# Expert pick one tile later, w2 phi for four experts side by side, routing and stores reordered

## The chip, the cores and the metric

The kernel runs on one core of a Trainium2 chip. The metric is device time of one execution in microseconds (us), here the median of three runs. The core has five engines that run their own queues and meet at semaphores: TensorE (PE, matmuls into PSUM banks), VectorE (DVE), ScalarE (ACT), GpSimd (POOL) and SyncE (SP, which here only issues DMAs). All DMAs of the core share 16 DMA engines.

## The reference

Three stages on fp32 data, 3072 tokens of width 512:

```python
# 1: retention, state per (batch, head), 768 steps
state = gamma * state + k_t^T v_t;   y_t = scale * q_t state        # x = y, [3072, 512]
# 2: top-1 mixture, 8 experts, hidden 1024
e = argmax(x @ w_gate); gate = softmax(x @ w_gate)[e] * sigmoid((x @ w_output_gate)[e])
x = gate * relu(x @ w1[e]) @ w2[e]
# 3: soft mixture, 32 slots (4 per expert)
logits = x @ phi
slot_in = softmax(logits, axis=tokens).T @ x;  slot_out = relu(slot_in @ w1'[e]) @ w2'[e]
out = softmax(logits, axis=slots) @ slot_out
```

## The kernel before

**Attention.** 24 tiles (T) of 128 tokens, four batches of six, in a loop on TensorE. A tile is `scores` (L1281), `kv_product` of the next tile (L1306), `q_times_state` (L1292), `x_gates` of the tile before (L1315, which turns x and multiplies it by the gate weights) and `scores_times_v` (L1327). VectorE does `y_keep` (L895, writes xT from PSUM), `state_second` (L874), `masked` (L888), `state_first` (L881) and then a third of a `pick`. GpSimd does `sdec` (L598) and `decay_k` (L588). `q_times_state` of tile i waits for `y_keep(i-1)`.

**Pick.** Every ROUND = 3 tiles one `pick(r_, part)` of three parts finds each token's expert and gate: part 0 sums the gate parts that ScalarE took from PSUM (`lg`, L911) and finds the maximum (`mx`, `lgs`, `cand`, `mw`), part 1 gives the one-hot `hot`, `og8`, `og`, part 2 the gate `g`. In tile i VectorE does part i % 3 of round i // 3 - 1, so part 0 comes in the first tile after a round. ScalarE keeps x (`x_keep`, L674 and L678), takes the exponentials (`pick_exps`) and six tiles later scales a tile of x by its gate and stores it to HBM (`x_store`, L691 and L693, on ScalarE's own DMA queue).

**Routing.** After the last pick: a running count `hsum` (L968), ranks by matmul (L1368, L1369), row and chunk of each token (`rk` to `t`), one-hot tiles `T`, `Tp` (L990, on VectorE), `rows`, 24 matmuls (L1377) that turn them into token numbers `idx`, and GpSimd's gather `gather_x` (L608) of 4 x 108 rows of x, which also waits until every x tile is stored.

**w2 phi.** The logits of stage 3 need w2[e] @ phi for each of 8 experts, so 2 MB of turned w2 per expert is loaded (`load_wT`, L468) into a ring of 16 KB units. Units 4 to 6 are the attention's input buffers until the tiles that use them are done. `w2_parts(e)` (L1352) is 8 matmuls of 32 weight columns by 512, four contraction parts each in its own 32-row group of banks 7 and 6; ScalarE copies both banks to `ah` (`w2_parts_keep`), `w2_sums` (L1358, 8 matmuls) adds the four groups and turns them, ScalarE keeps the result (`w2_phi_keep`). The next expert's parts wait for that. Experts 0 to 3 (`ROUTED`) stand between attention and the first h tile, 4 to 7 inside chunk 0.

**Chunks.** Chunk i (`MAIN` = 8, one per expert) is turned (`x_turn`, L1402), split in high and low parts, and multiplied by w1 in 8 `h_tile`s of 12 matmuls (L1387 to L1389); `rows_turn`, `logit_parts` and the slot softmax of the chunk before lie between them. A last stage does the slots' two products and the output. Order on each engine is the order of the program text.

## Time and profile before

| | us |
|---|---|
| three runs | 502.06, 503.71, 507.62 (median 503.71) |
| profiled execution, its own time | 504.26 |
| its span in the trace | 502.3 |
| attention, start to end of the last x_gates | 0 to 117.9 |
| first h tile of chunk 0 starts | 158.2 |
| first h tile of chunk 1 starts | 201.5 |
| TensorE busy | 440.8 |

Times in the trace count from the start of the span. A stretch of the program is short where TensorE has work and long where it waits; the table's two middle steps, 40.3 us and 43.3 us, are where the change works, apart from the attention loop itself.

### The profile page before, as it was taken

Reading aid. Unit: us, or ns where it says so; the run is one execution under the profiler, and the core shown is the slowest. Engines: PE = TensorE matmul, PEld = TensorE weight load, DVE = VectorE, ACT = ScalarE, POOL = GpSimd, SP = SyncE. Lnnn points to the kernel's source line nnn. Section 1 sums busy time; section 2 is a strip of 40 time slices with the busy share of each in tenths; the row PEclk is TensorE's granted clock in tenths of the full one; section 3 lists DMA queues with packets and bytes.
Section 4 is the critical chain, followed back from the end, with each engine's and each line's share of the span. In section 5 each row is a group of like instructions: output and inputs, shape, how many; then the busy total and the mean of one; then the engine's idle time right before and its main releaser. Section 6 shows DMA issues by size and latency. Waiting matters only on the chain.

```text
span 502.3 us, 13209 instructions
## 1 busy us (share of the span) xinstructions
PE 440.8 (88%) x5735; PEld 344.3 (69%) x5735; DVE 220.8 (44%) x465; ACT 172.3 (34%) x344; POOL 118.6 (24%) x120
## 2 busy tenths in 40 slices
PE   1769888884788999999999999999999999679981
PEld 1668778783537787887889878888788786224561
DVE  1345878774624023344454434454344533326242
ACT  1012333345323244435444343444443432102041
POOL 3323434310134003403433034231340220310000
PEclk9978999999576999999999999999999999689995
DMA  8955999999548664657838668387561656989988
GB/s 312 412 183 211 304 338 335 365 402 389 209 133 329 230 245 161 223 195 238 293 98 300 228 205 289 111 286 264 179 194 42 222 176 240 384 320 422 423 287 293
DMA packets 30569, 131.51 MB, mean 262 GB/s; under 512 B 4224, under 2 KB 11136, under 8 KB 22080
## 3 DMA queue, kind: packets, MB, share of 16 engines
q1 hardware_dynamic: 22896, 116.72, 63.8%
q0 software_dynamic: 4176, 7.93, 5.2%
q10 hardware_dynamic: 3456, 6.29, 3.3%
q8 instruction: 29, 0.48, 0.4%
q14 instruction: 12, 0.10, 0.1%
HBM read 117.63 MB, written 13.29 MB: 261 GB/s over the span
## 4 chain that ended last, share of the span: by engine, by line
PE 83%; DVE 4%; issue 4%; ACT 4%; DMA 2%; POOL 1%; ACTq 0%; SPq 0%; DVEq 0%; POOLq 0%
PE sbank L1387 11%; PE sbank L1389 10%; PE sbank L1388 10%; PE xbank L1315 6%; PE ybank L1449 6%; PE xbank L1492 3%; PE xbank L1358 3%; PE ybank L1474 3%; PE xbank L1352 3%; PE sbank L1613 3%; PE ybank L1580 3%; PE ybank L1292 3%; PE ybank L1327 2%; PE xbank L1429 2%; PE sbank L1281 2%
## 5 line engine op out<-in xcount | busy, mean ns | idle before, releaser
L1387 PE MATMUL sbank<-xT_hi,w_hi 128*128 128x432 f32 x256 | 98.0, 383 | 1.3 <-DVE xT_lo L1025 1.3
L1389 PE MATMUL sbank<-xT_hi,w_lo 128*128 128x432 f32 x256 | 92.6, 362 | 0.0
L1388 PE MATMUL sbank<-xT_lo,w_hi 128*128 128x432 f32 x256 | 92.4, 361 | 0.0
L720 ACT ACTIVATE hT<-sbank 128x432 f32<-128x432 f32 x64 | 34.0, 531 | 112.3 <-PE sbank L1389 112.3
L866 DVE TENSOR_TENSOR w_lo<-w_raw,w_hi 128x1024 fp32r<-128x1024 f32 x32 | 39.4, 1236 | 71.4 <-ACT w_hi L668 71.4
L615 POOL DMA_INDIRECT slot_logits<-lcur,logit_row_of_row x32 | 42.2, 1319 | 101.2 <-DVE lcur L1047 93.9
L608 POOL DMA_INDIRECT xg<-x_rows,token_of_row x32 | 34.5, 1078 | 121.6 <-PE ybank L1402 107.2
L1387 PEld LDWEIGHTS sbank<-xT_hi,w_hi 128*128 128x128 f32 x256 | 48.9, 191 | 12.6 <-issue 9.1
L1389 PEld LDWEIGHTS sbank<-xT_hi,w_lo 128*128 128x128 f32 x256 | 48.8, 191 | 2.3
L1388 PEld LDWEIGHTS sbank<-xT_lo,w_hi 128*128 128x128 f32 x256 | 49.1, 192 | 1.7
L674 ACT ACTIVATE xraw<-xbank 128x512 f32<-128x512 f32 x24 | 14.3, 597 | 84.0 <-PE xbank L1315 84.0
L1315 PE MATMUL xbank<-ident_and_gates,xT 128*128 128x144 f32 x200 | 33.8, 316 | 0.9 <-DVE xT L895 0.9
L668 ACT ACTIVATE w_hi<-w_raw 128x1024 fp32r<-128x1024 f32 x32 | 33.6, 1050 | 0.0
L1449 PEld LDWEIGHTS ybank<-const,hT 128*108 128x108 f32 x256 | 28.1, 131 | 6.4 <-issue 5.8
L1449 PE MATMUL ybank<-const,hT 128*108 128x128 f32 x256 | 32.1, 273 | 0.0
L1025 DVE TENSOR_TENSOR xT_lo<-ybank,xT_hi 128x432 fp32r<-128x432 f32 x32 | 17.3, 600 | 30.0 <-ACT xT_hi L715 30.0
L1315 PEld LDWEIGHTS xbank<-ident_and_gates,xT 128*128 128x128 f32 x200 | 28.2, 204 | 2.8 <-issue 1.0
L588 POOL TENSOR_TENSOR k_decayed<-qkv,const 128x512 f32<-128x512 f32 x24 | 25.1, 1044 | 18.2 <-DMA qkv<-in_qkv 11.6
L1306 PE MATMUL sbank<-qkv,k_decayed 64*64 64x64 f32 x800 | 18.8, 232 | 11.5 <-POOL k_decayed L588 7.0
L1030 DVE COPY h_rows<-ybank 108x512 f32<-108x512 f32 x32 | 22.0, 688 | 6.3 <-PE ybank L1449 6.1
L598 POOL TENSOR_TENSOR state_decayed<-state_second,const 128x256 f32<-128x256 f32 x20 | 12.3, 616 | 49.6 <-DVE state_second L874 38.4
L1281 PE MATMUL sbank<-qkv 64*64 64x64 f32 x768 | 17.3, 227 | 7.5 <-issue 3.8
(163 smaller groups left out, 634.1 us busy)
## 6 DMA issues: line engine op xcount, KB each, us to landing
units<-in_v SPq DMA_DIRECT2D x24, 1024.0 KB, 8.5
qkv<-in_qkv SPq DMA_DIRECT2D x23, 1024.0 KB, 8.0
units<-in_w2t SPq DMA_DIRECT2D x8, 2048.0 KB, 11.4
w_raw<-in_w SPq DMA_DIRECT2D x32, 512.0 KB, 4.2
w<-in_w SPq DMA_DIRECT2D x8, 2048.0 KB, 11.3
x_rows<-xraw ACTq DMA_DIRECT2D x24, 256.0 KB, 8.1
out<-orow SPq DMA_DIRECT2D x12, 512.0 KB, 5.3
units<-in_v SPq DMA_DIRECT2D x8, 512.0 KB, 4.4
```

The costliest lines, as they stand in the source:

```text
L588: pool.tensor_tensor(kdec[i % 2][:, :].rearrange("p (h d) -> p h d", d=HD), kv[i % NB][:, 0, :].rearrange("p (h d) -> p h d", d=HD), bc(co ...
L608: pool.indirect_dma_start(xg[0:SUB, s, :], None, x_d, bass.IndirectOffsetOnAxis(ap=at, axis=0)).then_inc(s_xg[s], 16)
L615: pool.indirect_dma_start(lt_d, bass.IndirectOffsetOnAxis(ap=at, axis=0), lcur[0:SUB, s, 0:SLOTS], None).then_inc(s_ltst, 16)
L668: act.activation(piece_of(w1_hi, p), piece_of(w1_raw, p), ACT.Copy).then_inc(s_hi1, 1)
L720: act.activation(hT[:, m, :], bank[OUT[m % 2]][:, 0:TC], ACT.Relu).then_inc(s_hT, 1)
L866: dve.tensor_tensor(piece_of(w1_lo, p), piece_of(w1_raw, p), piece_of(w1_hi, p).bitcast(F32), ALU.subtract).then_inc(s_lo1, 1)
L1281: mm = pe.matmul(sbank[x_, n, at:at + HALF], qk[c][h_, 1, a_, x_], qk[c][h_, 0, a_, x_], start=True, stop=True)
L1315: mm = pe.matmul(xbank[:, a_ // 2, a_ % 2 * GW:(a_ % 2 + 1) * GW], xT[c % 2][:, a_, :], gw144[:, a_, :], start=True, stop=True)
L1387: pe.matmul(out, wh, xh, start=first_, stop=False)
L1388: pe.matmul(out, wh, xl, start=False, stop=False)
L1389: return pe.matmul(out, wl, xh, start=False, stop=last_)
L1449: mm = pe.transpose(bank[TURN_BANK[s]][0:SUB, n_ * P:(n_ + 1) * P], hT[:, 4 * half + n_, s * SUB:(s + 1) * SUB], ident)
```

## The change

- `pick` runs one tile later: tile i does part (i - 1) % 3 of round (i - 1) // 3 - 1. `mw` moves from part 0 to part 1. Part 2 of round 6 comes after the last tile.
- `hsum` is computed right behind the last `hot`, inside the last pick.
- The bf16 constants are made by ScalarE at the start and in tile 3, not after the last store. `Tp` moves from VectorE to ScalarE.
- x has 12 buffers (NX), not 8. The last six x tiles are only scaled by ScalarE, and SyncE stores them, behind `load_wT(2)` and `load_wT(3)`, which are issued before the end of attention: units 5 and 4 come free with tiles 21 and 23.
- `load_wT(4)` is issued before the wait for the gather.
- w2 phi is done for four experts at once (GROUP): 32 matmuls with one expert per 32-row group, summed over the four contraction parts in PSUM, then two `w2_turn`s of four 128 x 128 transposes. The first half of group 0 stands behind the rank matmuls and ahead of the token-number matmuls; its second half is split around the first two `x_turn`s; its turns stand behind h tile 0. Group 1 stands behind h tiles 6 and 7.

```diff
             for p in range(1, NP):
                 load_w1(0, p)
+            sp.wait_ge(s_av, T - 2)
+            load_wT(2)
+            sp.wait_ge(s_kvd, T + 1)
+            load_wT(3)
+            for i in range(T - 2 * ROUND, T):
+                sp.wait_ge(s_gd, i + 1)
+                sp.dma_start(x_d.rearrange("(i p) m -> i p m", p=P)[i + 1], xraw[i % NX][:, :]).then_inc(s_xst[i % NX], 16)
             sp.wait_ge(s_av, T)
-            for e_ in range(2, ROUTED):
-                load_wT(e_)
+            load_wT(4)
             for s in range(NS):
                 sp.wait_ge(s_xg[s], 16)
-            load_wT(ROUTED)
-            load_wT(ROUTED + 1)
+            load_wT(5)
...
-                r_ = i // ROUND - 1
+                r_ = (i - 1) // ROUND - 1
                 if r_ >= 0:
-                    pick(r_, i % ROUND)
+                    pick(r_, (i - 1) % ROUND)
             y_keep(T - 1)
+            pick(T // ROUND - 2, 2)
...
-            def w2_parts(e_):
-                pe.wait_ge(s_wT[e_], 16)
-                if e_ > 0:
-                    pe.wait_ge(s_wp, e_)
-                for half in range(2):
-                    for k in range(KT):
-                        g_ = slice(k * SLOTS, (k + 1) * SLOTS)
+            def w2_parts(g_, half, ks):
+                for k in ks:
+                    for e_ in range(GROUP):
+                        if half == 0 and k == 0:
+                            pe.wait_ge(s_wT[GROUP * g_ + e_], 16)
                         at = k * FF + half * 512
-                        mm = pe.matmul(bank[7 - half][g_, :], phi[:, k, :], WT_AT[e_][:, at:at + 512], start=True, stop=True)
-                mm.then_inc(s_wr, 1)
+                        mm = pe.matmul(bank[7 - half][e_ * SLOTS:(e_ + 1) * SLOTS, :], phi[:, k, :], WT_AT[GROUP * g_ + e_][:, at:at + 512],
+                                       start=(k == 0), stop=(k == KT - 1))
+                if ks[-1] == KT - 1:
+                    mm.then_inc(s_wr, 1)
 
-            def w2_sums(e_):
-                pe.wait_ge(s_wk, 2 * (e_ + 1))
-                for m in range(FT):
-                    mm = pe.matmul(bank[7][:, m * SLOTS:(m + 1) * SLOTS], ah[:, m * P:(m + 1) * P], slotsum[:, 0:SLOTS], start=True, stop=True)
+            def w2_turn(g_, half):
+                pe.wait_ge(s_wk, 2 * g_ + half + 1)
+                for m in range(4):
+                    at = (4 * half + m) * P
+                    mm = pe.transpose(bank[7 - half][:, m * P:(m + 1) * P], ah[:, at:at + P], ident)
                 mm.then_inc(s_ws, 1)
...
-            w2_parts(0)
             pe.wait_ge(s_c16, 1)
             pe.wait_ge(s_r, routed("hsum"))
...
-            w2_sums(0)
-            w2_parts(1)
+            w2_parts(0, 0, range(KT))
             pe.wait_ge(s_rpool, 1)
+            pe.wait_ge(s_ract, 1)
...
-            w2_sums(1)
-            for e_ in range(2, ROUTED):
-                w2_parts(e_)
-                w2_sums(e_)
+            w2_parts(0, 1, range(2))
...
                 if s == 2:
+                    w2_parts(0, 1, range(2, KT))
                     pe.wait_ge(s_r, routed("load"))
                 x_turn(0, s)
...
                 if not c:
-                    w2_sums(6)
+                    pe.wait_ge(s_wp, 2)
+                    w2_parts(1, 0, range(KT))
...
-                    w2_parts(7)
+                    w2_parts(1, 1, range(KT))
+                    w2_turn(1, 0)
                     rows_turn(i, 1, 0)
                     rows_turn(i, 1, 1)
-                    w2_sums(7)
+                    w2_turn(1, 1)
+                    pe.wait_ge(s_wp, 4)
                     logit_parts(i)
```

On VectorE, in the attention, the first two tiles of a round stand in this order before (xT is `y_keep`, gate_logits is `lg`, expert_from_end is `mw`):

```order
L881 TENSOR_TENSOR state_first_92<-sbank,state_decayed 128x256
L911 TENSOR_REDUCE gate_logits<-gate_parts 128x48
L913 TENSOR_REDUCE mx<-gate_logits 128x3
L915 TENSOR_TENSOR lgs<-gate_logits,mx 128x24
L917 SCALAR_TENSOR_TENSOR cand<-lgs,const 128x24
L920 TENSOR_REDUCE expert_from_end<-cand 128x3
L895 TENSOR_TENSOR xT_137<-ybank,yscale 128x4x2x64
```

and the tile that holds part 1 in the changed kernel stands like this:

```order
L887 TENSOR_TENSOR state_first_91<-sbank,state_decayed 128x256
L939 TENSOR_REDUCE expert_from_end<-cand 128x3
L941 TENSOR_TENSOR hot<-cand,expert_from_end 128x3x8
L945 TENSOR_TENSOR og_128<-gate_logits,hot 128x24
L947 TENSOR_REDUCE og<-og_128 128x3
L901 TENSOR_TENSOR xT_137<-ybank,yscale 128x4x2x64
```

Part 0 is one instruction shorter and one tile later; part 1 is one instruction longer.

On TensorE, from the last `x_gates` to the first h tile, before (units is the turned w2, p_times_h is `ah`, tile_cols and rows_hot are the routing's one-hot tiles, xg the gathered rows):

```order
L1315 MATMUL xbank<-ident_and_gates,xT_138 128x144 x4
L1352 MATMUL xbank<-units,phi 32x512 x8
L1368 MATMUL sbank<-hot,const_100 128x192
L1369 MATMUL sbank<-hot_upto,const_100 128x192
L1370 MATMUL sbank<-hot_upto,const_100 128x8
L1358 MATMUL xbank<-const,p_times_h 128x32 x8
L1352 MATMUL xbank<-units,phi 32x512 x8
L1377 MATMUL ybank<-tile_cols,rows_hot 108x64 x24
L1358 MATMUL xbank<-const,p_times_h 128x32 x8
```

and in the changed kernel, whole:

```order
L1327 MATMUL xbank<-ident_and_gates,xT_138 128x144 x4
L1380 MATMUL sbank<-hot,const_100 128x192
L1381 MATMUL sbank<-hot_upto,const_100 128x192
L1382 MATMUL sbank<-hot_upto,const_100 128x8
L1362 MATMUL xbank<-units,phi 32x512 x16
L1389 MATMUL ybank<-tile_cols,rows_hot 108x64 x24
L1362 MATMUL xbank<-units,phi 32x512 x8
L1411 MATMUL ybank<-const,xg 128x108 x8
L1362 MATMUL xbank<-units,phi 32x512 x8
L1411 MATMUL ybank<-const,xg 128x108 x8
L1396 MATMUL sbank<-xT_hi,w_hi 128x432
```

Before, two experts' loads are used ahead of the token-number matmuls; now all four are, and the four 8-matmul sums are gone from here.

On SyncE's queue, behind the attention's inputs, the changed kernel has (units is `load_wT`, w_raw is `load_w1`):

```order
L473 DMA units<-in_w2t 128x4096
L467 DMA w_raw<-in_w 128x1024
L473 DMA units<-in_w2t 128x4096
L467 DMA w_raw<-in_w 128x1024 x3
L473 DMA units<-in_w2t 128x4096 x2
L498 DMA x_rows<-xraw_110 128x512
L498 DMA x_rows<-xraw_111 128x512
```

Four more x stores follow, and then `load_wT(4)` and `load_wT(5)`. Before, the four loads of the experts 2 to 5 follow the w_raw rows directly and no store stands on this queue.

## Rows read from the trace of the kernel before

**Rows 1.** The page: the span, and busy time by engine.

```profile
span 502.3 us, 13209 instructions
PE 440.8 (88%) x5735; PEld 344.3 (69%) x5735; DVE 220.8 (44%) x465; ACT 172.3 (34%) x344; POOL 118.6 (24%) x120
```

**Rows 2.** Chain that ended last, 60 to 64 us: start, length, what.

```profile
61.32 0.51 DVE gate_logits L911
...
62.59 0.69 DVE xT L895
...
63.42 0.69 PE ybank L1292 x32
```

**Rows 3.** Waits of all engines: total, times, longest.

```profile
PE ybank L1292 <- DVE xT L895: 7.7, 6, 1.3
```

**Rows 4.** Timeline of VectorE, 53 to 58 us: start, length, line, [idle before].

```profile
53.10 0.75 DVE L923 TENSOR_TENSOR hot<-cand,expert_from_end 128x24 bf16<-128x24 f32 x1
...
54.42 0.69 DVE L895 TENSOR_TENSOR xT<-ybank,yscale 128x512 f32<-128x512 f32 x1
...
56.52 0.42 DVE L881 TENSOR_TENSOR state_first<-sbank,state_decayed 128x256 f32<-128x256 f32 x1
...
57.06 0.45 DVE L932 TENSOR_SCALAR esum<-esum 128x3 f32<-128x3 f32 x1
...
57.84 0.68 DVE L895 TENSOR_TENSOR xT<-ybank,yscale 128x512 f32<-128x512 f32 x1
```

**Rows 5.** Timeline of GpSimd in the same tile.

```profile
56.45 1.04 POOL L588 TENSOR_TENSOR k_decayed<-qkv,const 128x512 f32<-128x512 f32 x1
```

**Rows 6.** Timeline of TensorE, 127 to 158 us.

```profile
127.31 0.34 PE L1368 MATMUL sbank<-hot,const 128*128 128x192 bf16 x1 [6.44 <-ACT const L710]
...
132.46 3.64 PE L1352 MATMUL xbank<-units,phi 128*32 128x512 f32 x16 [0.56 <-ACT w_phi L741]
136.03 1.82 PE L1377 MATMUL ybank<-tile_cols,rows_hot 128*108 128x64 bf16 x24
...
153.93 3.01 PE L1402 MATMUL ybank<-const,xg 108*128 108x108 f32 x16
158.20 0.73 PE L1387 MATMUL sbank<-xT_hi,w_hi 128*128 128x432 f32 x1 [1.26 <-DVE xT_lo L1025]
```

**Rows 7.** Timeline of GpSimd: the first gather.

```profile
139.41 1.20 POOL L608 DMA_INDIRECT xg<-x_rows,token_of_row  x1 [7.14 <-DVE more L1015]
```

**Rows 8.** Busy time in windows: PE, PEld, DVE, ACT, POOL, PEclk, DMA share, GB/s.

```profile
96.00:131.00 35.00, 23.63 (x728) 20.19 (x720) 21.22 (x65) 14.89 (x36) 4.28 (x7) 0.89 1.00 394
...
158.20:165.90 7.70, 7.70 (x28) 6.88 (x28) 3.35 (x3) 0.53 (x1) 3.88 (x2) 0.60 0.47 146
```

**Rows 9.** SyncE's timeline: the four w2 loads issued from the attention's end.

```profile
115.87 32.10 SPq L468 DMA_DIRECT2D units<-in_w2t  x4
```

**Rows 10.** Last attention input load, issued at 92.6: time to landing.

```profile
DMA to landing us min/median/max: 7.9/7.9/7.9
```

**Rows 11.** The last x store, issued at 126.2 on ScalarE's queue.

```profile
DMA to landing us min/median/max: 7.8/7.8/7.8
```

**Rows 12.** Expert 3's w2 load, issued at 116.2: time to landing.

```profile
DMA to landing us min/median/max: 14.4/14.4/14.4
```

**Rows 13.** The last two w1 pieces of chunk 0, issued at 95.3 and 95.8.

```profile
DMA to landing us min/median/max: 21.8/22.5/23.2
```

**Rows 14.** Gathers 0 and 1 of chunk 0, issued at 139.4 and 140.9.

```profile
DMA to landing us min/median/max: 3.6/3.6/3.6
```

**Rows 15.** Timeline of TensorE in chunk 0.

```profile
165.88 1.92 PE L1352 MATMUL xbank<-units,phi 128*32 128x512 f32 x16
...
170.19 1.87 PE L1358 MATMUL xbank<-const,p_times_h 128*128 128x32 f32 x16
...
201.53 0.46 PE L1387 MATMUL sbank<-xT_hi,w_hi 128*128 128x432 f32 x1
```

**Rows 16.** Expert 6's w2 load, issued at 166.3 behind a w1 piece.

```profile
DMA to landing us min/median/max: 9.6/9.6/9.6
```

More of the change, by code:

```diff
@@ L80 @@
 ROUTE = ["hsum", "t4", "rk", "k", "qi", "qf", "far", "r", "t",
-         "T", "Tp", "rows0", "rows1", "rows2", "idp", "idx", "lrow0", "pad0", "load",
+         "T", "rows0", "rows1", "rows2", "idp", "idx", "lrow0", "pad0", "load",
          "pad", "dump", "lrow", "more", "nmore", "n"]
@@ L223, in program @@
         lgp = put("gate_parts", [2 * ROUND, KT, 16], at=r)
-        xraw = [put(f"xraw{i}", [D], at=r) for i in range(NX)]
+        xraw = [put(f"xraw{i}", [D], at=r) for i in range(NX - NS)]
         mx = put("mx", [T], at=r)
@@ L257, in program @@
         assert r[0] <= x_area + 8 * KT * TC
+        r = [x_area + 8 * KT * TC]
+        xraw += [put(f"xraw{NX - NS + i}", [D], at=r) for i in range(NS)]
+        assert r[0] <= h_area
         r = [x_area]
@@ L399, in program @@
                 for u in [q01[:, :]] + [in_unit(n) for n in (2, 3, 4, 5, 6, 7, 0)] for half in range(2)]
-        WT_AT = [in_unit(n) for n in (2, 3, 4, 5, 6, 7, 3, 4)]
+        WT_AT = [in_unit(n) for n in (2, 3, 5, 4, 6, 7, 3, 5)]
         OUT_BANKS = ((0, 1), (6, 7))
@@ L698, in _ @@
                     x_store(i - 2 * ROUND)
-                if i % ROUND == 1 and i > ROUND:
+                if i % ROUND == 2 and i > ROUND:
                     pick_exps(i // ROUND - 1)
                 x_keep(i)
-            for i in range(T - 2 * ROUND, T - ROUND):
-                x_store(i)
-            pick_exps(T // ROUND - 1)
-            for i in range(T - ROUND, T):
-                x_store(i)
-            act.activation(const16[:, 2 * P + T:], const[:, C_IOTA:C_IOTA + P], ACT.Copy)
-            act.wait_ge(s_rest, 16)
-            act.activation(const16[:, 0:2 * P + T], const[:, C_TRI:C_TRI + 2 * P + T], ACT.Copy).then_inc(s_c16, 1)
+                if i == ROUND:
+                    act.wait_ge(s_rest, 16)
+                    act.activation(const16[:, 0:2 * P + T], const[:, C_TRI:C_TRI + 2 * P + T], ACT.Copy).then_inc(s_c16, 1)
+            x_scale(T - 6)
+            x_scale(T - 5)
+            pick_exps(T // ROUND - 1)
+            for i in range(T - 4, T):
+                x_scale(i)
             def x_high(i, s):
@@ L746, in slot_exp @@
                 act.activation(alpha, mold, ACT.Exp, bias=negm).then_inc(s_al, 1)
-            w2_parts_keep(0)
-            w2_phi_keep(0)
-            for e_ in range(1, ROUTED):
-                w1_high(0, e_ - 1)
-                w2_parts_keep(e_)
-                w2_phi_keep(e_)
-            w1_high(0, NP - 1)
+            w1_high(0, 0)
+            act.wait_ge(s_r, routed("T"))
+            act.activation(tcols[:, :, 0, :], tcols[:, :, 2, :], ACT.Copy, scale=const[:, C_P:C_P + 1]).then_inc(s_ract, 1)
+            w1_high(0, 1)
+            w2_parts_keep(0, 0)
+            w1_high(0, 2)
             for s in range(NS):
                 x_high(0, s)
+            w2_parts_keep(0, 1)
+            w1_high(0, 3)
             for i in range(MAIN):
@@ L786, in _ @@
                 rows_keep(i, 0, 2)
-                if not c:
-                    w2_parts_keep(6)
                 h_keep(i, 6)
                 if not c:
-                    w2_phi_keep(6)
+                    w2_parts_keep(1, 0)
                 if nxt:
@@ L895, in y_keep, with did, need, hot_upto @@
                 dve.tensor_tensor(by_bank(xT[i % 2]), ybank[:, :, 0:P].rearrange("p b (j t) -> p b j t", t=HALF), by_bank(yscale), ALU.mult).then_inc(s_y, 1)
+            def did(name, ins):
+                ins.then_inc(s_r, 1)
+            def need(name):
+                dve.wait_ge(s_r, routed(name))
+            def hot_upto():
+                flat = lambda t: t[:, :, :].rearrange("p e j -> p (e j)")
+                dve.wait_ge(s_rest, 16)
+                dve.wait_ge(s_pk, picked("hot", T // ROUND - 1))
+                did("hsum", dve.tensor_tensor_scan(flat(hsum), const[:, C_RST:C_RST + NE * T], flat(hot), 0.0, ALU.mult, ALU.add))
             def pick(r_, part):
@@ L966, in _ @@
             flat = lambda t: t[:, :, :].rearrange("p e j -> p (e j)")
-            dve.wait_ge(s_pk, picked("hot", T // ROUND - 1))
-            did("hsum", dve.tensor_tensor_scan(flat(hsum), const[:, C_RST:C_RST + NE * T], flat(hot), 0.0, ALU.mult, ALU.add))
             did("t4", dve.tensor_scalar(t4[:, :], mw[:, :], -NS / 64, NE * NS / 64, ALU.mult, ALU.add))
@@ L1073, in _ @@
             w1_low(0, 0)
+            w1_low(0, 1)
             for s in range(NS):
                 x_low(0, s)
-            for p in range(1, NP):
+            for p in range(2, NP):
                 w1_low(0, p)
@@ L1506, in _ @@
                     logits(i - 1)
+                else:
+                    w2_turn(0, 0)
+                    w2_turn(0, 1)
                 h_tile(i, 1)
@@ L1509, in _ @@
                     logits_turn(i - 1)
-                else:
-                    w2_parts(4)
                 h_tile(i, 2)
-                if not c:
-                    w2_sums(4)
                 h_tile(i, 3)
@@ L1517, in _ @@
                     p_turn(i - 1)
-                else:
-                    w2_parts(5)
                 h_tile(i, 4)
@@ L1529, in _ @@
                     rows_turn(i, 0, s)
-                if not c:
-                    w2_parts(6)
                 h_tile(i, 6)
                 if not c:
-                    w2_sums(6)
+                    pe.wait_ge(s_wp, 2)
+                    w2_parts(1, 0, range(KT))
                 if i + 1 < MAIN:
```

61 lines of the change are left out of this document (26 added, 35 removed).

## The prediction, made before the changed kernel was run

> **What bounds the kernel now.** I read the page first: TensorE is busy 440.8 of 502.3 us [rows 1], so time is won where TensorE waits or does work that can go. Three places are touched.
>
> In the attention loop the chain of waits runs, once in three tiles, from the gate parts on ScalarE to `lg` on VectorE at 61.32, and on through the pick to `y_keep` at 62.59 and `q_times_state` at 63.42 [rows 2]: part 0 waits for gate parts that were multiplied in this very tile, and `y_keep` is queued behind it. TensorE idles 7.7 us so, six times, up to 1.3 us each [rows 3].
>
> Between attention and chunk 0, from 117.9 to 158.2, TensorE does little and at the lower of its two clock levels: 8 matmuls of `w2_parts` take 3.64 us at 132.5 and 1.92 us (1.85 without overlap) at 165.9, where the granted clock is full again [rows 6, 15]. First it waits 6.44 us for the bf16 constants [rows 6]. The reader should see that two things meet here: the chain to the gather at 139.4 [rows 7], and the DMAs, which run at a share of 1.00 and 394 GB/s from 96 to 131 [rows 8].
>
> In chunk 0 (158.2 to 201.5) TensorE hardly idles; there only work can be saved.
>
> **The pick a tile later.** `y_keep` to `y_keep` is 3.42 us in a tile without stall, 54.42 to 57.84 [rows 4], and about 1.3 us more in a stalled one, six times [rows 3]. Late by a tile, part 0 finds its gate parts ready. But VectorE has only 57.84 - 56.86, 0.98 us, behind `state_first` (56.52, whose next instruction could start 0.34 later). Part 0 without `mw` is the chain from 61.32 to 62.59 less that instruction, about 1.1 us: 0.1 late, and in tiles 4, 10, 16, 22 not late, because these have no `state_first`. Part 1 gets longer by `mw`, 0.2 us. `hot` took 0.75 us at 53.10 [rows 4], because it stands behind GpSimd's `decay_k` (1.04 us, rows of the next tile [rows 5]); `mw` runs inside that wait, so `og` ends about 0.15 late. With seven parts 1 and three parts 0 late: 6 x 1.3 - 7 x 0.15 - 3 x 0.1, a gain of 6.5 us by the end of attention, and of 4.6 us at the last input load, which comes after four of the six stalls (4 x 1.34 - 0.8). Parts 2 keep their length and their inputs, since ScalarE's exponentials move with them. Twelve x buffers cost nothing: ScalarE waited for none.
>
> **The loads.** The 6.5 us are not won one for one, as the DMAs are full. Before, the last input was issued at 92.6 and landed 7.9 us later at 100.5 [rows 10]; the last x store was issued at 126.2 and landed 7.8 us later at 134.1 [rows 11]. Between these the same bytes move in both kernels (four w2 loads, four w1 pieces, the last 13 stores), without a pause worth naming. So in the changed kernel the last of them lands 4.6 us earlier, at 129.5, however early it is issued. The order changes: six stores of 256 KB now stand behind expert 3's load, 1.57 MB at 394 GB/s [rows 8], 4.0 us. Expert 3's w2 lands at 129.5 - 4.0 = 125.5, against 116.2 + 14.4 = 130.6 before [rows 12].
>
> The Trainium skill ("DMA: Bandwidth & Descriptors", Queues, rings and completion order) has each DMA engine take turns between the queues of the issuing engines, packet by packet. By that rule the stores on ScalarE's own queue took bandwidth from expert 3's load, and moving them behind it is worth what they took. The trace agrees only in part, since the last stores landed after that load (134.1 against 130.6); if none of their bytes had been ahead of it, the load would land at 126.1 rather than 125.5.
>
> **Routing and the way to the first h tile.** The constants are early and `hsum` follows `hot`, so the rank matmuls run some 3 us behind the last `x_gates`, not 9.4. `rk` to `rows` follow on VectorE, shorter by `Tp`; all that is done by about 123. It no longer sets the end: the token-number matmuls now stand behind `w2_parts(0, 0)`, and this waits for experts 2 and 3. Of its 16 matmuls 13 stand behind the last load: 13/8 x 3.64 = 5.9 us at the lower clock [rows 6], to 131.4. I take the lower clock since TensorE idles before it, as it did in the trace before the rank matmuls (6.44 us [rows 6]) and had the lower clock behind them. Then:
> - 24 token-number matmuls 1.82 [rows 6]: 133.2
> - to the first gather, as from 137.85 to 139.41 [rows 6, 7], 1.56: 134.8. The stores have landed at 129.5 and don't hold it. That edit costs nothing, and only here does the wait of GpSimd change.
> - gather 1 lands 1.5 + 3.6 = 5.1 later [rows 14]: 139.9
> - `x_turn` of it 3.01 / 4 = 0.75 [rows 6]: 140.7
> - the last 8 of group 0's parts, cold again after the wait, 3.64: 144.3
> - `x_turn` 2 and 3, 1.5: 145.8; xT_hi and xT_lo, 1.26 [rows 6]: **147.1**, against 158.2.
>
> That is 11.1 us. `load_wT(4)` now runs beside the gather; it starts at 129.5 and needs about 5 us, so it meets only the first piece, which is not the last one waited for. `w1_high` and `Tp` on ScalarE lie in the wait for the loads.
>
> **Chunk 0.** Four sums of 1.70 (1.87 with overlap [rows 15]) go, 6.8; four turns of 4 transposes come, and 16 records of such transposes take about as long as 16 of the sums, so 4 x 0.87 = 3.5. Parts stay 32 matmuls. Saved 3.3 us. Added waits: `logit_parts(0)` now waits for the copies of both halves of group 1, about 0.6 us more than before. Expert 7's load is a second: it is needed at h tile 6, and is issued behind h tile 3. From h tile 1's end (call it 0) the w1 piece and expert 6 land by 0.4 + 9.6 = 10.0 [rows 16], another w1 piece at 11.2, expert 7 5 us on at 16.2; TensorE gets there with five h tiles of 2.55 and 1.75 of row turns, at 14.5. So 1.7 us of wait, between 0 and 3. Last, the first two h tiles took 7.7 us at a clock of 0.60 [rows 8] and take 5.1 at full clock; before them now stand 3.64 us of dense parts, so I give back half of the 2.6: 1.3. Sum: 3.3 - 0.6 - 1.7 + 1.3 = **2.3 us**.
>
> The Trainium skill ("TensorE: Matmul & The Clock Gate", HAM oscillation — how this bites in real kernels) says that bursts between waits for DMA each start cold again. By it the 1.3 us would not come back, as the gather's wait stands before the parts, and the time would be 1.3 us longer. The clock of 0.60 agrees with it for the old order [rows 8]; the new one isn't in this trace.
>
> From chunk 1 on nothing is changed, and the loads are issued by TensorE's progress.
>
> **Sum.** 504.26 (the profiled execution's own time, 2.0 above its span) - 11.1 - 2.3 = 490.9; that execution is 0.55 above the median of the three runs, so **490.3 us**.
>
> **Rivals.**
> - *The stores, not expert 3's load, hold the gather.* If the load lands well before the stores and the clock holds, the gather starts about a microsecond behind 129.5, 4.3 us before my 134.8, and the parts before `x_turn` 2 may run at 1.85, not 3.64: 490.3 - 4.3 - 1.8, 484 to 486. For it: an earlier issue of both loads. Against it: the share of 1.00 [rows 8].
> - *The pick gains nothing.* VectorE has 0.98 us for 1.1 [rows 4], and GpSimd's `decay_k` can cost it more [rows 5]; or the attention's inputs, at 12% more rate, come late. Then the stall only changes place, the 4.6 us at the loads go, and the time is 495.
> - *Slower.* `w2_parts(0, 0)` stands ahead of the token-number matmuls and the gather, so each microsecond that expert 3's load comes later costs one. The new way from that load to the first h tile is 147.1 - 125.5 = 21.6 us; with the 2.3 of chunk 0 it breaks even at a landing of 138.9. The longest landing of the trace is 23.2 us [rows 13]. From an issue near the old one, 115.9 [rows 9], that gives 139.1, 504; issued at about 107, as the semaphores now allow, 130. To be 1% slower it must land at 144.
>
> **Chances.** Forecast as worked out (486 to 494) 0.72; stores hold the gather (484 to 486) 0.12; pick gains nothing (495 to 498) 0.13; slower or level through the load 0.03. The range goes from the lowest of these, less 1 us for the spread of a median of three, to the upper end of the third, **483 to 498**. A measurement of this kernel tells about 1%, 5 us, from no change. Faster by over 1% is all below 498.7, 0.95; within 1% 0.03; slower 0.02.
>
> **What the new profile would show.** Tile to tile 3.4 to 3.6 us without the six stalls; if `q_times_state` still waits for xT by 1 us in every third tile, the pick step was wrong. The last `x_gates` ending near 111.4. A long idle time of TensorE before `w2_parts(0, 0)`, ended by a DMA at about 125.5; if it ends at 120, the loads' step is wrong. The gather at 134.8, the first h tile at 147, `h_tile(1, 0)` at 188, and the same 300.8 us from there to the end. The prediction fails if a later stage gives the time back, for instance if the slot stage waits for its weights instead.

## The result and the profile after

The changed kernel takes 484.92 us (median of five, 483.48 to 487.95), the kernel before 502.82 in the same comparison (five runs, 500.71 to 507.62). The ratio is 0.9655, 95% interval 0.961 to 0.970, some 17 us. The forecast was 490.3 with a range of 483 to 498: the time lies in it, 5.4 us below the value. It lies also just below the 486 to 494 that the forecast's own mechanism was given, and in the 484 to 486 of a rival whose mechanism did not occur; the section on the prediction says how it got there. Executions that lie over 1.5% above the quickest of the same kernel are left out of the ratios here and below, but not out of the medians.

The profiled execution took 487.95 us with a span of 486.1, against 504.26 and 502.3. It is the slowest of the five, so a part of the difference to the median is its own. By landmarks of the two traces:

| us in the trace | before | after | gained in this step |
|---|---|---|---|
| last attention input landed | 100.5 | 95.8 | 4.7 |
| last x_gates ends | 117.9 | 111.1 | (6.8) |
| expert 3's w2 landed | 130.7 | 124.7 | |
| first gather | 139.4 | 132.95 | |
| first h tile of chunk 0 | 158.2 | 146.5 | 11.7 so far |
| first h tile of chunk 1 | 201.5 | 183.3 | 6.5 |
| last logit parts of chunk 7 | 422.4 | 404.15 | 0.0 |
| end | 502.3 | 486.1 | -2.0 |

First the page of the changed kernel, the answer to [rows 1]:

```profile
span 486.1 us, 12961 instructions
PE 426.6 (88%) x5623; PEld 327.8 (67%) x5623; DVE 220.3 (45%) x464; ACT 166.3 (34%) x329; POOL 119.2 (25%) x120
```

TensorE has 14.2 us less busy time and only 2.0 less idle time. By stretches of the two traces: attention is as busy as before and idles 6.5 us less; from there to the first h tile TensorE is busy 7.7 us less (27.1 to 19.4) and idles 2.8 more; in chunk 0 it is busy 7.9 us less (42.9 to 35.0) and idles 1.4 more; in the last stage it is busy 1.8 us more.

The waits of all engines of the changed kernel (total, times, longest), against [rows 3]:

```profile
PE ybank L1304 <- DVE xT L901: 1.0, 3, 0.3
...
PE xbank L1362 <- DMA units<-in_w2t: 7.4, 3, 3.5
...
PE xbank L1438 <- ACT w_phi L753: 0.8, 1, 0.8
```

The 7.7 us for `y_keep` have become 1.0; the other rows are the new waits, for the w2 loads and for the copies of group 1.

VectorE's timeline in a tile with part 1, to be read beside [rows 4, 5]:

```profile
53.19 0.69 DVE L901 TENSOR_TENSOR xT<-ybank,yscale 128x512 f32<-128x512 f32 x1 [0.20 <-PE ybank L1339]
...
55.29 0.42 DVE L887 TENSOR_TENSOR state_first<-sbank,state_decayed 128x256 f32<-128x256 f32 x1
55.63 0.17 DVE L939 TENSOR_REDUCE expert_from_end<-cand 128x3 f32<-128x24 f32 x1
55.84 0.56 DVE L941 TENSOR_TENSOR hot<-cand,expert_from_end 128x24 bf16<-128x24 f32 x1
...
56.75 0.68 DVE L901 TENSOR_TENSOR xT<-ybank,yscale 128x512 f32<-128x512 f32 x1
```

From `y_keep` to `y_keep` it is 3.56 us, 0.14 more than the 3.42 of an undisturbed tile. `hot` got shorter, from 0.75 to 0.56, by about the time that `mw` now takes ahead of it.

TensorE's timeline from attention to the first h tile, against [rows 6]:

```profile
109.87 1.22 PE L1327 MATMUL xbank<-ident_and_gates,xT 128*128 128x144 f32 x8 [0.91 <-DVE xT L901]
114.32 0.24 PE L1380 MATMUL sbank<-hot,const 128*128 128x192 bf16 x1 [3.23 <-DVE hot_upto L913]
...
120.00 1.91 PE L1362 MATMUL xbank<-units,phi 128*32 128x512 f32 x2 [3.49 <-DMA units<-in_w2t]
124.78 5.30 PE L1362 MATMUL xbank<-units,phi 128*32 128x512 f32 x26 [2.87 <-DMA units<-in_w2t]
130.00 1.39 PE L1389 MATMUL ybank<-tile_cols,rows_hot 128*108 128x64 bf16 x24
131.32 1.92 PE L1362 MATMUL xbank<-units,phi 128*32 128x512 f32 x16
136.59 0.59 PE L1411 MATMUL ybank<-const,xg 108*128 108x108 f32 x4 [3.35 <-DMA xg<-x_rows,token_of_row]
139.04 0.98 PE L1411 MATMUL ybank<-const,xg 108*128 108x108 f32 x4 [1.86 <-DMA xg<-x_rows,token_of_row]
139.95 3.64 PE L1362 MATMUL xbank<-units,phi 128*32 128x512 f32 x16
143.53 1.70 PE L1411 MATMUL ybank<-const,xg 108*128 108x108 f32 x8
146.49 0.46 PE L1396 MATMUL sbank<-xT_hi,w_hi 128*128 128x432 f32 x1 [1.26 <-DVE xT_lo L1036]
```

Each part of the forecast's chain can be read off: the 13 matmuls behind the last load (x26), the token numbers behind them, one half of the remaining parts at full clock (1.92) and one at the lower (3.64). GpSimd's first gather, the answer to [rows 7]:

```profile
132.95 1.20 POOL L615 DMA_INDIRECT xg<-x_rows,token_of_row  x1 [12.64 <-DVE more L1026]
```

The times to landing of expert 3's w2 (issued at 106.55), against [rows 12], and of the last x store (issued at 117.2), against [rows 11]:

```profile
DMA to landing us min/median/max: 18.2/18.2/18.2
...
DMA to landing us min/median/max: 11.4/11.4/11.4
```

So the load lands at 124.7 and the stores by 128.6. Both are issued earlier and take longer.

The busy windows of chunk 0, its first two h tiles, and the last stage (PE, PEld, DVE, ACT, POOL, PEclk, DMA share, GB/s), against [rows 8]:

```profile
146.50:183.30 36.80, 35.00 (x233) 25.99 (x233) 8.88 (x11) 13.41 (x24) 5.78 (x5) 1.00 0.70 266
146.50:151.60 5.10, 5.10 (x30) 4.90 (x31) 2.21 (x2) 1.26 (x2) 1.77 (x1) 1.00 0.74 274
404.10:486.10 82.00, 61.47 (x564) 31.42 (x556) 28.63 (x59) 15.05 (x36) 6.37 (x6) 0.82 0.90 348
```

The chunk starts at full clock, where it had 0.60 for its first 7.7 us before.

### The profile page after: what moved, and what is told of

The parts are those of the page before. It is cut to its first block, busy times and chain, and to the rows that moved or that the text cites. A ratio compares the mean times of both kernels' runs of the same rounds, so it can differ in the third digit from the quotient of the medians.

```text
span 486.1 us, 12961 instructions
## 1 busy us (share of the span) xinstructions
PE 426.6 (88%) x5623; PEld 327.8 (67%) x5623; DVE 220.3 (45%) x464; ACT 166.3 (34%) x329; POOL 119.2 (25%) x120
## 4 chain that ended last, share of the span: by engine, by line
PE 74%; DMA 11%; issue 7%; DVE 3%; POOL 3%; ACT 1%; SPq 0%; POOLq 0%; DVEq 0%; ACTq 0%
PE sbank L1396 11%; PE sbank L1398 10%; PE sbank L1397 10%; DMA units<-in_w2t 6%; PE ybank L1458 6%; PE xbank L1501 3%; PE ybank L1483 3%; PE sbank L1619 3%; PE xbank L1362 3%; PE xbank L1327 3%; PE ybank L1586 3%; PE ybank L1411 3%; DMA qkv<-in_qkv 2%; PE xbank L1438 2%; POOL k_decayed L595 2%
## 5 line engine op out<-in xcount | busy, mean ns | idle before, releaser
L1396 PE MATMUL sbank<-xT_hi,w_hi 128*128 128x432 f32 x256 | 96.4, 377 | 1.3 <-DVE xT_lo L1036 1.3
L1398 PE MATMUL sbank<-xT_hi,w_lo 128*128 128x432 f32 x256 | 91.6, 358 | 0.0
L1397 PE MATMUL sbank<-xT_lo,w_hi 128*128 128x432 f32 x256 | 91.3, 357 | 0.0
L622 POOL DMA_INDIRECT slot_logits<-lcur,logit_row_of_row x32 | 42.2, 1318 | 102.2 <-DVE lcur L1058 94.9
L1362 PE MATMUL xbank<-units,phi 128*32 128x512 f32 x128 | 23.0, 733 | 7.4 <-DMA units<-in_w2t 7.4
```

Source lines behind the costliest of these rows:

```text
L622: pool.indirect_dma_start(lt_d, bass.IndirectOffsetOnAxis(ap=at, axis=0), lcur[0:SUB, s, 0:SLOTS], None).then_inc(s_ltst, 16)
L1362: mm = pe.matmul(bank[7 - half][e_ * SLOTS:(e_ + 1) * SLOTS, :], phi[:, k, :], WT_AT[GROUP * g_ + e_][:, at:at + 512], start=(k == 0), sto ...
L1396: pe.matmul(out, wh, xh, start=first_, stop=False)
L1397: pe.matmul(out, wh, xl, start=False, stop=False)
L1398: return pe.matmul(out, wl, xh, start=False, stop=last_)
```

## The experiments

All times are medians; ratios are to the kernel before on the same chip. "Changed" stands for the changed kernel. The first four rows come from one chip, the next four from a second and the last four from a third; the changed kernel was timed on the first of them, so for the other eight the ratios are the better comparison.

| run | us | ratio, 95% | runs |
|---|---|---|---|
| changed, again | 485.2 | 0.9644 (0.9595 to 0.9693) | 6 |
| pick in its old tile | 489.9 | 0.9731 (0.9683 to 0.9779) | 6 |
| token-number matmuls first | 482.2 | 0.9563 (0.9517 to 0.9610) | 6 |
| w2 loads issued late | 486.4 | 0.9655 (0.9607 to 0.9703) | 6 |
| w2 phi per expert | 491.0 | 0.9788 (0.9757 to 0.9819) | 6 |
| last stores on ScalarE's queue | 487.9 | 0.9724 (0.9694 to 0.9754) | 5 |
| constants and count late | 484.5 | 0.9652 (0.9622 to 0.9681) | 5 |
| before, with the later pick alone | 500.8 (495.0 for the three executions in the ratio) | 0.9843 (0.9802 to 0.9884) | 7 |
| last parts behind h tile 0 | 490.0 | 0.9753 (0.9710 to 0.9795) | 6 |
| tokens first, stores ahead of expert 3 | 481.8 | 0.9578 (0.9541 to 0.9615) | 8 |
| the same, second half in the chunk | 484.2 | 0.9617 (0.9571 to 0.9662) | 6 |
| 8 x buffers | 484.3 | 0.9632 (0.9593 to 0.9670) | 7 |

### The changed kernel again

> The changed kernel once more, unedited, so that the other kernels of this call have it on the same chip. Every theory expects 485 us (480 to 490), a ratio near 0.9655 to the kernel before.

It took 485.2 us (484.0 to 489.0). Its first h tile starts at 144.1, not 146.5: the start of attention alone moves by 1 to 2 us between executions, so landmarks of different traces are compared below from the landing of the last input, and the times by medians.

### The pick in its old tile

```diff
-                r_ = (i - 1) // ROUND - 1
+                r_ = i // ROUND - 1
                 if r_ >= 0:
-                    pick(r_, (i - 1) % ROUND)
+                    pick(r_, i % ROUND)
             y_keep(T - 1)
-            pick(T // ROUND - 2, 2)
```

`mw` goes back to part 0 and `pick_exps` to i % 3 == 1.

> The changed kernel with the pick in its old tile again (part i % 3 of round i // 3 - 1 in tile i, mw in part 0). Theory: attention gets 6.8 us longer, but only the 4.7 us by which the last input load landed earlier count, as the loads bind behind it: 4.7 us slower than the changed kernel, expert 3's w2 lands near 129.4. Rival one: attention's end binds, 6.8 us or more. Rival two: the pick's place is hidden behind other waits, 0 us.

Measured: 489.9 us, 4.7 more than the changed kernel on the same chip. The row of waits is the old one again:

```profile
PE ybank L1303 <- DVE xT L901: 7.7, 6, 1.3
```

Attention ends at 117.0, 7.1 us later than in the changed kernel's second trace (109.9), but expert 3's w2 lands at 128.4 against 122.7, 5.7 later, and these two executions are 5.85 us apart (490.53 and 484.68). So the time moved with the landing and not with attention's end. The first rival expected 6.8 or more; its 492 lies at the upper edge of the runs (489.0 to 492.4), so time and landing together speak for the theory, if not by a wide margin.

### Token-number matmuls first

```diff
-            w2_parts(0, 0, range(KT))
             pe.wait_ge(s_rpool, 1)
             pe.wait_ge(s_ract, 1)
             ... 24 matmuls ...
             mm.then_inc(s_rp, 1)
+            w2_parts(0, 0, range(KT))
             w2_parts(0, 1, range(2))
```

> The changed kernel with the 24 token-number matmuls ahead of w2_parts(0, 0). Theory: the wait for expert 3's w2 (124.7) no longer stands before the gather, which then starts behind the last x store, 128.6, so near 129.5 and not 132.95; the first h tile comes 3.4 us earlier (143.1), and if the clock is still full when gather 1 lands, 1.8 more. So 3.4 us faster than the changed kernel, up to 5.2. Rival: something else paces the gather or the x_turns (TensorE's own work of group 0), under 1 us.

Measured: 482.2 us, 3.0 less than the changed kernel; its slowest run (483.7) is quicker than that kernel's quickest (484.0). TensorE and GpSimd of this run:

```profile
119.91 2.83 PE L1388 MATMUL ybank<-tile_cols,rows_hot 128*108 128x64 bf16 x24 [5.58 <-POOL tile_cols L626]
...
135.85 3.64 PE L1362 MATMUL xbank<-units,phi 128*32 128x512 f32 x16
...
141.87 0.47 PE L1396 MATMUL sbank<-xT_hi,w_hi 128*128 128x432 f32 x1 [1.41 <-DVE xT_lo L1036]
```

```profile
129.84 1.21 POOL L615 DMA_INDIRECT xg<-x_rows,token_of_row  x1 [9.98 <-issue]
```

The token numbers are ready at 122.7 and the gather starts at 129.84, behind the last store (128.6). The in-order wait for expert 3's load cost the changed kernel these 3 us. The clock was at the lower level when gather 1 landed (3.64), so the extra 1.8 us did not come.

### w2 loads issued late

```diff
-            sp.wait_ge(s_av, T - 2)
-            load_wT(2)
-            sp.wait_ge(s_kvd, T + 1)
-            load_wT(3)
+            sp.wait_ge(s_av, T)
+            load_wT(2)
+            load_wT(3)
```

> The changed kernel with both early w2 loads (experts 2 and 3) issued only at the end of attention, near 109, in place of 102.2 and 106.6, still ahead of the six x stores. Theory: the DMAs are full, the loads before these land until 114.2, so a later issue changes nothing: within 1 us of the changed kernel, and expert 3 lands at 124.7 plus up to 1. Rival: the issue time counts, and it lands 2.4 to 6.8 us later, with as much more time.

Measured: 486.4 us, 1.2 more, with ratios of 0.9655 and 0.9644, so not to be told apart. The two loads, issued at 108.3 and 108.7, took

```profile
DMA to landing us min/median/max: 10.9/13.2/15.4
```

so expert 3 lands at 124.0, 29.6 us behind the last input, against 28.9 and 28.5 in the two traces of the changed kernel. Issued 3 us later, it lands about 1 us later: the queue in front sets the landing.

### w2 phi per expert

The `w2_parts`, `w2_sums` and their copies of the kernel before replace the grouped ones, at their old places; all else stays changed.

> The changed kernel with w2 phi one expert at a time again, as in the kernel before (parts, sums, four in front of chunk 0 and four in it); pick, loads, stores, constants and routing as changed. Theory: the two forms trade. In front of chunk 0 the old form doesn't wait for expert 3's load ahead of the token-number matmuls, the gather starts behind the stores near 129.5, and TensorE's own four experts at the lower clock end near 139.3, so the first h tile starts near 143.6, 2.9 us earlier than in the changed kernel; chunk 0 then takes 43.3 and not 36.8 us. Sum: 3.6 us slower than the changed kernel. Rival: the side-by-side form carries most of the gain, 8 us slower or more.

Measured: 491.0 us, 5.8 more by medians and some 7 by the ratios. It lies between theory (3.6) and rival (8), by the ratios nearer to the rival. The chunk cost what was expected (42.2 us, clock 0.96):

```profile
144.20:186.40 42.20, 41.81 (x280) 32.57 (x280) 8.81 (x11) 15.17 (x29) 6.78 (x6) 0.96 0.62 219
```

against 36.5 to 36.8. But the first h tile came at 144.2, as in the changed kernel (144.1) and not 2.9 earlier. TensorE's row shows where that went:

```profile
116.98 3.46 PE L1380 MATMUL xbank<-const,p_times_h 128*128 128x32 f32 x16 [3.53 <-ACT p_times_h L751]
```

The sums of expert 0 wait for its copies, which are queued on ScalarE behind the six scalings. The gather did start early, at 129.3, but TensorE was still in its own chain of parts, copies and sums. Of the parts that were undone one at a time grouping is the largest, and nearly all of it is chunk 0 (5.4 to 5.7 us).

### Last stores on ScalarE's queue

```diff
-            for i in range(T - 2 * ROUND, T):
-                sp.wait_ge(s_gd, i + 1)
-                sp.dma_start(x_d..., xraw[i % NX][:, :])
...
-                x_scale(i)
+                x_store(i)
```

> The changed kernel with the last six x stores issued by ScalarE on its own queue again. By turns between the queues a part of their 1.57 MB goes ahead of expert 3's w2, so it lands up to 3.8 us later than 124.7, I expect 2.3, and the time is as much longer. Rival: order between queues doesn't matter, 0 us; or the scalings, each 0.45 us further apart, count on top.

Measured: 487.9 us, 2.7 more by medians; the ratio is 0.9724 (from 0.9694) against 0.9644 (up to 0.9693) and 0.9655 (up to 0.970), so the intervals touch and the loss is barely clear of the spread. The expected 2.3 is not far off, but what was to cause it did not happen. Expert 3's w2 lands at 124.6, 29.2 us behind the last input, 0.3 to 0.7 later than before the edit, not 2.3. The last store, issued at 118.6, needs

```profile
DMA to landing us min/median/max: 14.1/14.1/14.1
```

and lands at 132.7. The gather starts 1.3 us later:

```profile
133.97 2.03 POOL L612 DMA_INDIRECT xg<-x_rows,token_of_row  x1 [13.98 <-DVE chunk_count L1028]
```

The row names VectorE's last routing instruction, which ended 0.2 us before; 1.3 us is also what lay between the last store and the gather in the run with the token numbers first (128.6 and 129.84), so either can be what it waited for. Without the stores in front of it on SyncE, `load_wT(4)` is issued at 108.7 and not 117.6, and lands at 130.1, ahead of the last store; in the changed kernel it lands at 133.4, behind it. My reading is that SyncE's order is worth something because it keeps expert 4's load behind the stores, not because it keeps the stores behind expert 3's. No run holds that load back alone, so this is not shown. In this trace the first h tile comes 50.8 us behind the last input, against 50.7 and 49.9, so at most 1 us of the 2.7 is seen there; the rest I can't place.

### Constants and count late

```diff
-            act.wait_ge(s_const, 16)
-            act.activation(const16[:, 2 * P + T:], ...)
             for i in range(T):
...
+            act.activation(const16[:, 2 * P + T:], ...)      # behind the last x_scale
...
-                    if r_ == T // ROUND - 1:
-                        hot_upto()
```

> The changed kernel with the bf16 constants made by ScalarE only behind the last scaling, and the running count behind the whole last pick. Theory: the rank matmuls come some 5 us later (119 and not 114.3) and the rows near 127, but TensorE is in w2_parts(0, 0) behind expert 3's load until 130.0: 0 us, within 1. Rival: the routing chain still sets the gather, 3 to 5 us slower.

Measured: 484.5 us, ratio 0.9652: no difference. The wait for the constants is back and costs nothing:

```profile
116.01 0.32 PE L1377 MATMUL sbank<-hot,const 128*128 128x192 bf16 x1 [6.34 <-ACT const L719]
...
122.85 5.32 PE L1359 MATMUL xbank<-units,phi 128*32 128x512 f32 x26 [3.00 <-DMA units<-in_w2t]
```

It ends 6.8 us before the load that TensorE waits for next. In the kernel before no load stood behind the constants, and there the wait did lie on the chain that ended last. But the constants themselves were little of it. ScalarE scaled six tiles and issued their stores until 126.57, then made the constants, then the copies that expert 0's sums wait for:

```profile
126.83 0.42 ACT L710 ACTIVATE const<-const 128x280 bf16<-128x280 f32 x1
127.16 0.58 ACT L736 ACTIVATE p_times_h<-xbank 128x512 f32<-128x512 f32 x1
127.63 0.59 ACT L737 ACTIVATE p_times_h<-xbank 128x512 f32<-128x512 f32 x1
```

Both constants took 0.6 us (126.61 to 127.25), so by these rows early constants alone would have brought the sums there about 0.6 us forward, not 6.4. That is an estimate; no run has the kernel before with early constants.

### The kernel before with the later pick alone

> The kernel before with the later pick alone (part i - 1, mw in part 1, 12 x buffers). Theory: behind attention TensorE's own chain binds there, not a load, so the 6.8 us of attention come through whole: 6.8 us faster than the kernel before (ratio 0.9865), where undoing the same edit in the changed kernel cost 4.7. Rival: the DMAs bind here too, 4.7 us.

The ratio is 0.9843 (0.9802 to 0.9884), 5.8 to 9.9 us, which would be the whole of attention's gain. But it rests on three executions (493.3 to 496.3); four others took 500.8 to 502.3, and the median of all seven, 500.8, is only 1.2 us below the kernel before. So this run does not decide between 6.8 and 4.7. The profiled execution is one of the four. Its attention ends at 111.65, but it has TensorE's lower clock from 118 to 149 throughout:

```profile
118.00:149.00 31.00, 24.48 (x123) 15.04 (x123) 10.14 (x24) 9.30 (x17) 5.66 (x5) 0.50 0.60 224
```

where the kernel before had a mean of 0.72 from 118 to 154. Its first h tile comes 59.8 us behind the last input, against 57.7: 2.1 us of what the pick had won were lost again on the way. The old order alternates 3.6 us of dense parts with sums and waits there, and in these two traces not the same bursts were granted the full clock. How often that happens, two sets of runs can't say.

### Last parts behind h tile 0

```diff
                 if s == 2:
-                    w2_parts(0, 1, range(2, KT))
...
                 else:
+                    w2_parts(0, 1, range(2, KT))
                     w2_turn(0, 0)
```

`w2_turn(0, 1)` moves with it, from ahead of h tile 1 to behind it, here and in the last variant of the next section.

> The changed kernel with the last 8 matmuls of group 0's parts moved from between x_turn 1 and 2 to behind h tile 0. It asks what the dense parts right ahead of the h tiles are worth through the clock. Theory: the first h tile comes 3.6 us earlier, near 142.9, but at the lower clock, so the first two h tiles take 7.7 and not 5.1 us (2.6 lost), and the parts cost 1.85 in the chunk: 0.8 us slower than the changed kernel. Rival: the clock doesn't hang on it, and it is 1.8 us faster.

Measured: 490.0 us, ratio 0.9753, about 5 us slower. TensorE of this run:

```profile
141.37 0.95 PE L1411 MATMUL ybank<-const,xg 108*128 108x108 f32 x4 [0.61 <-DMA xg<-x_rows,token_of_row]
142.96 0.98 PE L1411 MATMUL ybank<-const,xg 108*128 108x108 f32 x4 [0.64 <-DMA xg<-x_rows,token_of_row]
145.21 0.73 PE L1396 MATMUL sbank<-xT_hi,w_hi 128*128 128x432 f32 x1 [1.26 <-DVE xT_lo L1036]
```

and its chunk 0:

```profile
145.20:185.70 40.50, 39.39 (x248) 27.98 (x248) 8.99 (x11) 14.11 (x25) 4.62 (x5) 0.93 0.70 263
```

The clock behaves as the theory had it: 0.93 in the chunk, with 40.5 us for 36.8. What I missed is that the parts stood in a wait that exists anyway. Gathers 2 and 3 land at 141.4 and 142.9, so the first h tile, 49.6 us behind the last input against 50.7 and 49.9, comes 0.3 to 1.1 us earlier, and not 3.6. In this kernel work in the wait for the gather was nearly free, and with it the h tiles started at full clock.

### Stores ahead of expert 3, and the second half in the chunk

The first has the token-number matmuls ahead of `w2_parts(0, 0)` and `load_wT(3)` behind the six stores; the second also has all of `w2_parts(0, 1)` behind h tile 0.

> The kernel with the token-number matmuls ahead of w2_parts(0, 0), and also with the six x stores ahead of expert 3's w2 on SyncE's queue. Theory: the stores land near 125 in place of 128.6 and the gather starts near 126; expert 3 lands near 128.6, parts of group 0 follow without a wait for the gather, and the first h tile starts at 141: 0.9 us faster than with the matmuls moved alone, 3.9 us faster than the changed kernel (481). Rival: each microsecond that expert 3's load is later is paid, and it is 4 us slower than with the matmuls moved alone (486).

> As the one with the stores ahead of expert 3's load, and with the whole second half of group 0's parts behind h tile 0. Theory: the first h tile starts 3.7 us earlier (137.3) with the clock full from the parts before, and the chunk gets 3.7 us longer; the waits for the gather that stood between go: 480 to 481. Rival: the x_turns stand alone in the gather's wait, the h tiles start at the lower clock, 2.6 us worse, 483.

Measured: 481.8 and 484.2 us. The first equals the version with the matmuls moved alone (482.2). Its stores land at 121.8 and its gather starts at 123.6, 6.3 us earlier, but TensorE is held by the load, which lands at 127.95:

```profile
128.00 8.28 PE L1362 MATMUL xbank<-units,phi 128*32 128x512 f32 x42 [4.11 <-DMA units<-in_w2t]
136.21 0.96 PE L1411 MATMUL ybank<-const,xg 108*128 108x108 f32 x8
```

and gather 1, issued at 125.1, lands at 135.7, among the two loads of 2 MB: 10.6 us, where gathers issued behind the stores and loads took 3.5 to 4.5. What the gather won, the load lost. The second starts its h tiles at 139.0, 3.1 us earlier from the last input's landing than the first (43.9 and 47.0), where the theory had 3.7, but at the lower clock:

```profile
139.00:143.50 4.50, 4.50 (x12) 3.80 (x12) 1.07 (x1) 0.00 (x0) 2.64 (x3) 0.50 0.95 371
```

Its chunk 0 takes 42.4 us. The rival had the mechanism and nearly the size (483), the theory had neither.

### 8 x buffers

```diff
-NB, NX = CH, 12
+NB, NX = CH, 8
```

> The changed kernel with 8 x buffers and not 12. The keep of tile 21 (at 105.0) then waits for the store of tile 13, which landed at 106.7 in the changed kernel. Theory: attention ends up to 1.7 us later, but the loads behind it bind: within 1 us of the changed kernel. Rival: the wait passes through x_gates into the end of attention and on to the time, 2 us slower.

Measured: 484.3 us, ratio 0.9632: no difference, though ScalarE now waits for stores in attention, and TensorE once for ScalarE by 1.4 us. In the profiled execution, the slowest of the seven (489.4), attention ends at 113.2 and not at 109.9 to 111.1; how much of that is the buffers' doing is not shown. ScalarE's waits over the whole span:

```profile
ACT xraw L681 <- DMA x_rows<-xraw: 21.7, 10, 2.8
```

## Why the prediction was right, and where it was off

- **The pick a tile later.** Right in mechanism and size: attention ends 6.8 us earlier (6.5 said), the last input lands 4.7 earlier (4.6), part 1 makes its tile 0.14 longer (0.15). Undoing it costs 4.7 us, against the rival by which it gains nothing. That the first two meet so closely is in part luck: in the second trace of the changed kernel they are 8.1 and 6.3.
- **The loads.** Right: expert 3 lands at 124.7 (125.5 said), the stores at 128.6 (129.5). That the time follows the landing and not attention's end is seen in the run with the pick in its old tile; whether the same edit was worth more in the kernel before is not shown. The Trainium skill's turns between queues ("DMA: Bandwidth & Descriptors", Queues, rings and completion order) were weighed on expert 3's load, and there they mattered little: with the stores on the other queue expert 3 was late by at most 0.7 us. In that run expert 4's load ran beside the stores instead, and these landed 4.5 us later behind the last input (37.3 against 32.8); that the one caused the other is argued, not shown.
- **To the first h tile.** 146.5 against 147.1. The 13 matmuls took 5.3 and not 5.9, and the token numbers 1.4 and not 1.8, as the clock came back at 128.2 in the middle; the prediction had the lower clock for the whole of this stretch, which cost it 1.0 us. The landing was 0.8 earlier. Against that, gather 1 took 6.05 us from the start of the gather, and not 5.1. That the routing chain is hidden is shown by the run with late constants.
- **Chunk 0: the step that was mis-sized.** The term "2.3 us" measured 6.5. Its sizes were off, all to the same side. (a) Four turns at 0.87 are wrong by two: the row of sums counts two records for a matmul, and a transpose is one. Two turns, 8 transposes, took 149.73 - 148.94 = 0.8 us, so four take about 1.65 and not 3.5. (b) The clock gave back the whole 2.6 us, not half: TensorE had the lower clock from 139.0 to 145.2, through the 3.64 us of parts and the 1.7 us of `x_turn`s behind them, and the full one from then on, so the first two h tiles ran at 1.00. The run with these parts moved shows it from the other side. The Trainium skill's rule that bursts between waits for DMA start cold ("TensorE: Matmul & The Clock Gate", HAM oscillation — how this bites in real kernels) held for the burst itself, which ran cold behind the gather's wait, and not for what follows it. (c) Expert 7's load held TensorE for 1.0 us, not 1.7, and the copies of group 1 for 0.8 where a like wait of 0.4 went, so 0.4 more and not 0.6. The rows for (a) and (c):

```profile
148.94 1.03 PE L1371 MATMUL xbank<-const,p_times_h 128*128 128x128 f32 x8
149.73 0.45 PE L1396 MATMUL sbank<-xT_hi,w_hi 128*128 128x432 f32 x1
...
167.81 3.62 PE L1362 MATMUL xbank<-units,phi 128*32 128x512 f32 x26 [1.02 <-DMA units<-in_w2t]
```

- **Behind chunk 0.** Chunks 1 to 7 took 220.9 us in both. The last stage took 2.0 us more, 82.0 against 79.9, with as many matmuls (564) and 1.8 us more busy time at a mean clock of 0.82 and not 0.85. All the other traces with an edit, and the second of the changed kernel, have 80.5 to 82.2 there, the kernel before with the later pick among them (81.6), so it does not hang on the new w2 phi. Why, and whether 79.9 was a lucky trace, stays open.
- **The sum.** 11.7 + 6.5 - 2.0 is 16.2, where 13.4 was forecast. That is 2.8 us of the 5.4 by which the time lies below the forecast: 4.2 from chunk 0 and 0.6 from the way to it, less 2.0 in the last stage. The other 2.5 us come from which execution was profiled, 0.55 above its median before and 3.0 above it after. The single edits, undone one at a time, cost 4.7 (pick), 5.8 to 7 (grouping), 2.7 to 4 (stores' queue) and nothing (constants, early issue, buffers); that is 13 to 16 of the 17.9 us between the medians, and the rest is not assigned. The earlier `load_wT(4)` was not tested alone.
- **The rivals.** The time, 484.9, falls into the range of the rival in which the stores hold the gather (484 to 486), and that is a coincidence. The gather started at 132.95, behind the token numbers, 4.35 us after the last store had landed, where that rival had it at about 130.5. The stores did not hold the gather in the changed kernel; they do once the token numbers go first, and 482.2 is below what that rival gave (484 to 486), since chunk 0 was mis-sized in it too. The slower rival's mechanism is real, the in-order wait ahead of the gather, and its price in this kernel is 3.0 us.

## What to carry to other kernels

When the DMAs are full, as here, an engine's gain counts only as far as it moves the last transfer that somebody waits for: ask for the landing, not for the issue. A wait for a load in an in-order queue belongs behind everything that others wait for; moving 24 matmuls ahead of it won 3 us more, the best single version here (481.8 with the stores ahead as well is no better). Work that has to be done anyway was cheapest here in a wait right ahead of the densest stretch, where the clock was also up afterwards. An edit that removes the most visible idle time, here 6.4 us for the constants, can be worth nothing: ask what the engine would wait for next. And when you size a step from a row, check how many records the row counts for an instruction; that was worth 1.9 us of this forecast's error.

## What the runs showed of the hardware

- The lower clock (0.50 of full) stood over 118 to 149 in an execution of the kernel before with the later pick, whose TensorE was busy 24.5 of these 31.0 us. In the changed kernel it stood from 139.0 to 145.2, while TensorE was busy 6.16 of 6.2 us, and full clock came behind that. The seven executions of the kernel before with the later pick differed by up to 9.0 us: three took 493.3 to 496.3 at a mean granted clock of 0.935 to 0.950, four 500.8 to 502.3 at 0.921 to 0.925.
- A gather of 108 rows landed 3.5 to 4.5 us after its issue in the changed kernel and with the token numbers first (DMA share 0.31 and 0.58 meanwhile), and 8.5 to 10.6 us after it with the stores ahead of expert 3's load, where two loads of 2 MB were under way (share 0.88).
- The three `rows` instructions take 2.98 us in the kernel before and 4.26 when they start beside GpSimd's multiply, which itself takes 2.22 and not 1.47; the multiply by the token index on VectorE had stood between them. Before:

```profile
132.41 2.98 DVE L994 TENSOR_TENSOR rows_hot<-const,row_of_token 128x864 bf16<-128x864 bf16 x3
```

```profile
130.80 1.47 POOL L619 TENSOR_TENSOR tile_cols<-tile_cols,const 128x768 bf16<-128x768 bf16 x1 [24.42 <-DVE tile_cols L987]
```

And in the changed kernel:

```profile
117.93 4.26 DVE L1005 TENSOR_TENSOR rows_hot<-const,row_of_token 128x864 bf16<-128x864 bf16 x3
```

```profile
118.09 2.22 POOL L626 TENSOR_TENSOR tile_cols<-tile_cols,const 128x768 bf16<-128x768 bf16 x1 [17.35 <-DVE tile_cols L1000]
```

Of the 1.73 us that `Tp` took on VectorE only 0.45 are won that way. The Trainium skill ("SBUF — State Buffer", Who interferes with whom) has an instruction of VectorE with two SBUF inputs contend with one of GpSimd that reads SBUF; the two rows of the changed kernel, against 2.98 and 1.47 before, agree.
